# Output-weight split and gate-block splits redistributed over three engines in a fused attention and gating kernel

## What was changed

- The output weights are rounded (woh) on ScalarE ahead of g_t2h, and their remainder (wol) is made by VectorE behind g_t1l, no longer by GpSimd between z22l and the second gl.
- g_t2h, the rounded half of a sum of blocks of w_sg, moves to other memory (byte 20480, which product 0 reads as z11h), and is made once product 0 is done.
- w22l goes from VectorE to GpSimd, behind g_t3l; g_t4l on GpSimd comes behind g_s4l.
- On VectorE, strip_lo(g_s1l) and the first sums come ahead of g_t2l.

```diff
--- before.py
+++ after.py
@@ -210,7 +210,7 @@
         w22l = at("w22l", 101888, SG_W, F32R)
         g_t1 = at("g_t1", 137216, SG_W)
         g_t1l = at("g_t1l", 137216, SG_W, F32R)
-        g_t2h = at("g_t2h", 4096, SG_W, F32R)
+        g_t2h = at("g_t2h", 20480, SG_W, F32R)
         acc = at("acc", 143360, NCH * KD * CH)
         gh = at("gh", 20480, NCH * KD * CH, F32R)
         gl = at("gl", 167936, NCH * KD * CH, F32R)
@@ -707,7 +707,8 @@
             make_gate_t(g_t4, g_t4, g_t2, ALU.subtract)
             pool.wait_ge(g_t_made, 3)
             gate_w_lo(g_t3l, g_t3, g_wh[1], 6)
-            gate_w_lo(g_t4l, g_t4, g_wl[1], 7)
+            pool.wait_ge(g_t1_made, 1)
+            gate_w_lo(w22l, w22, g_wl[0], 5)
 
             def late_z_lo(low, raw_z, s, rounded):
                 pool.wait_ge(g_z_hi, rounded)
@@ -715,6 +716,7 @@
                                    ).then_inc(g_z_late, 1)
 
             late_z_lo(g_s4l, g_s4, 0, 6)
+            gate_w_lo(g_t4l, g_t4, g_wl[1], 7)
 
             def gated_lo(n):
                 pool.wait_ge(gh_done, n + 1)
@@ -723,8 +725,6 @@
 
             gated_lo(0)
             late_z_lo(z22l, z22, 1, 7)
-            pool.wait_ge(out_hi, 1)
-            pool.tensor_tensor(wol[:, :], wow[:, :], woh[:, :].bitcast(F32), ALU.subtract).then_inc(out_lo, 1)
             for n in range(1, len(PARTS)):
                 gated_lo(n)
 
@@ -938,10 +938,12 @@
                         act.wait_ge(g_s_made, 4)
                         gate_strip(1, g_s3)
             act.wait_ge(gate_done, NWIDE * KD)
+            gate_strip(2, g_s1)
+            act.wait_ge(out_in, 16)
+            act.activation(woh[:, :], wow[:, :], ACT.Copy).then_inc(out_hi, 1)
+            act.wait_ge(sg_done, KD)
             act.wait_ge(g_t_made, 2)
             gate_w(g_t2h, g_t2)
-            gate_strip(2, g_s1)
-            act.wait_ge(sg_done, KD)
             act.wait_ge(g_t1_made, 1)
             gate_w(g_wh[0], g_t1)
             gate_w(g_wl[0], w22)
@@ -952,8 +954,6 @@
             act.wait_ge(sg_done, 3 * KD)
             gate_strip(0, g_s4)
             gated_hi(0)
-            act.wait_ge(out_in, 16)
-            act.activation(woh[:, :], wow[:, :], ACT.Copy).then_inc(out_hi, 1)
             act.wait_ge(sg_done, 4 * KD)
             gate_strip(1, z22)
             for n in range(1, len(PARTS)):
@@ -1270,13 +1270,14 @@
             dve.wait_ge(g_t_made, 3)
             dve.wait_ge(gate_done, NWIDE * KD)
             dve.tensor_tensor(g_t1[:, :], w22[:, :], g_t2[:, :], ALU.subtract).then_inc(g_t1_made, 1)
+            strip_lo(g_s1l, g_s1, 2, 5)
+            for n in range(KD):
+                first_sums(n)
             dve.wait_ge(g_t1_made, 1)
             gate_w_lo(g_t2l, g_t2, g_t2h, 3)
-            for n in range(KD):
-                first_sums(n)
-            strip_lo(g_s1l, g_s1, 2, 5)
             gate_w_lo(g_t1l, g_t1, g_wh[0], 4)
-            gate_w_lo(w22l, w22, g_wl[0], 5)
+            dve.wait_ge(out_hi, 1)
+            dve.tensor_tensor(wol[:, :], wow[:, :], woh[:, :].bitcast(F32), ALU.subtract).then_inc(out_lo, 1)
 
 
             for n in range(KD):
@@ -1558,10 +1559,10 @@
             pe.wait_ge(g_w_dve, 2)
             gate_product(4, x2h, g_s1l, g_wh[0], g_t1l, 2 * DM, T)
             pe.wait_ge(g_z_late, 1)
-            pe.wait_ge(g_w_dve, 3)
+            pe.wait_ge(g_w_lo, 4)
             gate_product(5, x2h, g_s4l, g_wl[0], w22l, 0, T)
             pe.wait_ge(g_z_late, 2)
-            pe.wait_ge(g_w_lo, 4)
+            pe.wait_ge(g_w_lo, 5)
             gate_product(6, x2h, z22l, g_wl[1], g_t4l, DM, T)
 
             pe.wait_ge(out_lo, 1)
```

## What the kernel has to compute

```python
def _moe2_ref(x, w_in, g_ln, w_sg, b_sg, w_out):
    h = x @ w_in
    c = np.float32(np.sqrt(2.0 / np.pi))
    h = 0.5 * h * (1.0 + np.tanh(c * (h + 0.044715 * h ** 3)))
    d_ff = h.shape[-1]
    u, v = (h[..., :d_ff // 2], h[..., d_ff // 2:])
    mu = np.mean(v, axis=-1, keepdims=True)
    var = np.mean((v - mu) ** 2, axis=-1, keepdims=True)
    v_n = (v - mu) / np.sqrt(var + 1e-06) * g_ln
    v_s = np.einsum('ts,bsd->btd', w_sg, v_n) + b_sg[None, :, None]
    gated = u * v_s
    return (x + gated @ w_out).astype(np.float32)
```

## Where the time went without the edit

| | |
|---|---|
| time, median of 3 | 371.6 us (370.37 to 372.12) |
| the profiled execution's own time | 370.88 us |
| its span in the profile | 368.9 us |
| PE (TensorE) busy | 349.1 us, 95% |
| DVE (VectorE) busy | 256.2 us, 69% |
| ACT (ScalarE) busy | 176.4 us, 48% |
| POOL (GpSimd) busy | 175.9 us, 48% |
| granted TensorE clock from 285 us on | 1.00 |
| split of 128x2048 on POOL (ul, L677) | 4704 ns, mean of 3 |
| split of 128x1152 on POOL (g_t3l, L692) | 2692 ns |

### One profiled run, no edit

The page is one execution under the profiler, slowest core; times in us unless marked ns, Lnnn a source line. Parts: engine busy times, 40 slices in busy tenths (PEclk is TensorE's granted clock), DMA queues, the critical chain, the costliest instruction groups (busy, mean ns, idle before and its releaser), DMA issues.

```text
span 368.9 us, 6229 instructions
## 1 busy us (share of the span) xinstructions
PE 349.1 (95%) x2496; PEld 307.5 (83%) x2496; DVE 256.2 (69%) x477; ACT 176.4 (48%) x279; POOL 175.9 (48%) x101
## 2 busy tenths in 40 slices
PE   7779879999999999999999999999999999979996
PEld 3667667877799999999988888888888999977885
DVE  3889986899779999998523223325993859996222
ACT  1779998799964335460442325136443523322000
POOL 2475733898869000424529984019200045996000
PEclk9989999999999999999999999999999999999999
DMA  7999959000000000300302226000000300001222
GB/s 254 413 404 407 384 184 356 0 1 2 1 2 0 2 0 0 115 0 2 100 0 59 57 57 258 0 0 2 0 0 2 114 0 2 1 0 59 85 108 93
DMA packets 10685, 32.48 MB, mean 88 GB/s; under 512 B 1312, under 2 KB 2592, under 8 KB 9888
## 3 DMA queue, kind: packets, MB, share of 16 engines
q1 hardware_dynamic: 10656, 32.07, 23.6%
HBM read 28.92 MB, written 3.15 MB: 87 GB/s over the span
## 4 chain that ended last, share of the span: by engine, by line
PE 58%; DVE 18%; ACT 10%; POOL 5%; issue 5%; DMA 1%; SPq 0%; DVEq 0%; ACTq 0%
PE ps L1329 38%; PE ps L1470 4%; PE ps L1471 3%; PE ps L1472 3%; POOL gl L721 3%; ACT probs L741 2%; DVE resid L1129 2%; DVE probs L1002 2%; DVE y L1118 2%; PE ps L1540 2%; PE ps L1539 2%; PE ps L1538 2%; POOL wol L727 2%; PE ps L1348 2%; DMA vt<-v_t 1%
## 5 line engine op out<-in xcount | busy, mean ns | idle before, releaser
L741 ACT ACTIVATE probs<-probs,negmax 128x120 f32<-128x120 f32 x96 | 30.3, 385 | 10.0 <-DVE negmax L1002 10.0
L1129 DVE TENSOR_TENSOR resid<-resid,ps 128x384 f32<-128x384 f32 (+3 forms) x28 | 25.2, 945 | 6.7 <-PE ps L1472 6.7
L1192 DVE SCALAR_TENSOR_TENSOR resid<-ps,resid 128x512 f32<-128x512 f32 x12 | 8.3, 692 | 24.1 <-PE ps L1329 24.1
L1470 PE MATMUL ps<-w1h,x 128*128 128x384 f32 x72 | 24.1, 335 | 0.6 <-issue 0.6
L1470 PE MATMUL ps<-w0h,zh 128*128 128x384 f32 x72 | 24.2, 337 | 0.4 <-DVE t1l L1135 0.4
L1201 DVE BATCH_NORM_STATS2 stats<-vraw 128x6 f32<-128x512 f32 x12 | 8.3, 694 | 22.6 <-ACT vraw L912 22.6
L1319 DVE TENSOR_TENSOR resid<-resid,ps 128x512 f32<-128x512 f32 x12 | 8.2, 687 | 21.6 <-PE ps L1329 21.6
L677 POOL TENSOR_TENSOR ul<-resid,uh 128x2048 fp32r<-128x2048 f32 x3 | 14.1, 4704 | 16.6 <-ACT uh L883 16.6
L1229 DVE SCALAR_TENSOR_TENSOR acc<-ps,gln,acc 128x384 f32<-128x384 f32 (+1 forms) x28 | 18.6, 721 | 4.5 <-PE ps L1540 4.5
L692 POOL TENSOR_TENSOR g_t3l<-g_t,g_wh 128x1152 fp32r<-128x1152 f32 x1 | 2.7, 2692 | 39.2 <-ACT g_wh L896 39.2
L1329 PE MATMUL ps<-gh,woh 128*128 128x512 f32 x48 | 18.8, 391 | 2.8 <-POOL gl L721 2.8
(11 more groups left out here) (212 smaller groups left out, 1174.6 us busy)
## 6 DMA issues: line engine op xcount, KB each, us to landing
vs<-v_win SPq DMA_DIRECT2D x8, 780.0 KB, 8.5
kt<-k_t SPq DMA_DIRECT2D x8, 400.0 KB, 7.0
qs<-q_t SPq DMA_DIRECT2D x8, 384.0 KB, 5.7
vt<-v_t SPq DMA_DIRECT2D x8, 384.0 KB, 6.7
out<-resid SPq DMA_DIRECT2D x12, 256.0 KB, 2.0
t<-w_tokr SPq DMA_DIRECT2D x2, 1152.0 KB, 8.2
raw_in<-w_in SPq DMA_DIRECT2D x8, 256.0 KB, 2.7
g_t<-w_sg SPq DMA_DIRECT2D x3, 576.0 KB, 7.1
```

What stands on the lines that cost most here:

```text
L741: last = act.activation(p, p, ACT.Exp, bias=negmax[s][:, j:j + 1], scale=-1.0)
L1129: dve.tensor_tensor(into, into, ps[:, TOK_BANKS[q][n], 0:CH].unsqueeze(1).broadcast_to([P, len(range(first, end, step)), CH]), ALU.add).th ...
L1192: dve.scalar_tensor_tensor(out=wide_tile(resid, k, c), in0=bank_b(k)[:, 0:WIDE], scalar=0.0, in1=wide_tile(resid, k, c), op0=ALU.max, op1= ...
L1470: pe.matmul(dst, zh_q[:, z], wh_q[:, w], start=j == 0, stop=False)
```

## A guess before measuring

It took TensorE's idle of 2.75 us before the output product as the removable time; with that product starting near 331.15 instead of 332.81, 1.65 us is gained: 371.6 - 1.65 = 369.9 us, range 368.5 to 371.5.

## On the chip

New time over old: 0.9935, so faster.

| | before | after |
|---|---|---|
| time, median of 10 | 371.68 us (370.37 to 372.78) | 369.1 us (368.49 to 371.15) |
| ratio to before, 95% interval | | 0.9935 (0.9913 to 0.9956) |
| profiled execution's own time, span | 370.88, 368.9 us | 371.15, 369.0 us |
| PE (TensorE) busy | 349.1 us | 348.8 us |
| POOL (GpSimd) busy | 175.9 us | 174.3 us |

The kernel is 0.65% faster, about 2.4 us of 371.68, with an interval of 1.6 to 3.2 us. The two spans do not show it: the profiled execution of the changed kernel was the slowest of its ten. It reaches product 0 1.93 us later, in code that the diff does not touch. The two kernels have therefore to be compared from the start of product 0. From there the output product comes 46.70 - 44.93 = 1.77 us earlier.

A forecast was written before the change was run, and what follows sets the result against it.

The forecast's parts named there:

- What bounds the stage: TensorE before the output product: its idle of 2.75 us, ended by the third gl on GpSimd, is about the removable time.
- Whether wol's inputs come in time: VectorE in the first third: inputs are there, and it has g_t2l at about 295.7, 3 us before product 2 starts.
- The give-back: GpSimd's g_t4l behind g_s4l ends near 314.4; the output product starts near 331.15 instead of 332.81, 1.65 us gained.
- The exclusion behind it: VectorE's SBUF-to-SBUF gate multiplies and GpSimd's subtractions seem to exclude each other: first multiply 3.47 us, wol 6.14 against 4.70.
- The way to end slower: g_t4l gets in before the first multiply at 310.2; TensorE stalls 1.9 us at product 5; about 372.6 us.

## Afterwards

### Why the prediction was right in its order of events and short in its sum

**The main cause.** The gain comes from taking the 6.1 us split of the output weights (wol) out of GpSimd's list, where it stood ahead of the second and third gl, for which TensorE waited. (A split is the subtraction that makes the remainder of a rounded matrix.) TensorE's idle before the output product fell from 2.75 to 0.98 us, and the output product starts 44.93 us after product 0, where it was 46.70. With wol alone put back on GpSimd, the idle was 3.59 us and the kernel took 373.62 us, ratio to before 1.0056 (1.003 to 1.0082): without this move the rest of the diff, the earlier rounding of the output weights included, makes the kernel slower.

**What bounds the stage.** The prediction took the idle of 2.75 us as all that could be won. The trace agrees: in the kernel that kept wol on VectorE and put the two gate splits back, nothing of the idle was left, and the output product came 2.69 us earlier than before (44.01 for 46.70). The times do not: that kernel was 4.1 us faster than before, with an interval of 2.9 to 5.2 us that lies wholly above 2.75.

**Whether wol's inputs come in time.** It said that VectorE would have g_t2l about 9.6 us after product 0 starts, 3 us ahead of product 2. It ended at 297.51 - 288.04 = 9.5 us. The new place of wol on VectorE costs nothing: it takes 2.28 us and VectorE waits 1.34 us for TensorE right behind it.

**The give-back.** It said that only 1.65 of the 2.75 us would come, because g_t4l behind g_s4l is held up by the first gate multiply, pushes gl 0 and z22l back, and with them the second multiply. These steps came out (microseconds from the start of product 0):

| ends | predicted | after |
|---|---|---|
| g_t4l | 28.3 | 28.3 |
| first gl | 31.8 | 31.8 |
| z22l | 35.3 | 35.2 |
| second multiply | 37.0 | 36.9 |
| second gl | 42.0 | 42.0 |
| 512-element multiply | 42.6 | 42.5 |
| third gl | 44.9 | 44.8 |
| output product starts | 45.0 | 44.9 |

The gain in the trace is 1.77 us for 1.65. With the two splits put back where they had been (w22l on VectorE, g_t4l ahead of g_s4l), the output product came another 0.92 us earlier and the kernel took 367.85 us, ratio to before 0.9891 (0.9859 to 0.9923). g_t4l behind g_s4l is thus the part of the diff that takes back a third of what could be won (0.92 of 2.69 us). w22l on GpSimd cost nothing, as g_s4l behind it started no later (20.60 us after product 0 for 20.59).

**The exclusion behind it.** That VectorE's multiplies and GpSimd's subtractions exclude each other was read from durations alone. Two kernels show it. With g_s4l and g_t4l filled with zeros and not computed, the first multiply took 1.76 us instead of 3.47. With a further subtraction started on GpSimd 0.25 us behind wol, wol took its 2.29 us and the subtraction 4.60 us, where splits of its size took 2.69. The Trainium skill says the same in "SBUF — State Buffer", section "Who interferes with whom": a VectorE instruction with two SBUF inputs contends with a GpSimd instruction that reads SBUF, not with one that only writes it. The trace agrees on both halves, as the multiply ran over GpSimd's memset in its undisturbed 1.76 us.

**The way to end slower.** It said that g_t4l might get in ahead of the first multiply and stall product 5 by 1.9 us, for 372.6 us. This did not happen: g_s4l ends at 312.15 us, the waiting multiply ends 1.61 us later, and g_t4l is the one that is stretched, to 4.23 us.

**Where it was short.** The prediction said 369.9 us and the median is 369.1 us. It put 1.65 us as the whole gain, the idle priced by its length alone; the ratio gives 2.4 us, with an interval of 1.6 to 3.2. As the forecast was 0.46% faster and the measured gain is 0.65% (0.44% to 0.87%), it was close to a coin toss on which side of 0.5% the time would fall. For this kernel alone the trace's 1.77 us lies in the interval, and scatter could explain the rest. The other kernels speak against scatter alone:

| against the kernel before, us | start of the output product in the trace | measured, by the ratio |
|---|---|---|
| the change | -1.77 | -2.4 (-3.2 to -1.6) |
| the two gate splits put back | -2.69 | -4.1 (-5.2 to -2.9) |
| wol alone put back | +0.84, and 2.8 more behind it at the lower clock | +2.1 (+1.1 to +3.1) |
| wol put back, idle filled with matmuls | +0.91 | 0.0 (-0.8 to +0.8) |
| before, idle filled with matmuls | +0.04 | -0.8 (-1.9 to +0.3) |

Every measured value is 0.6 to 1.6 us lower than the trace has it. All five are taken against the kernel before, in three sessions. Its profiled execution (370.88 us) was faster than its medians (371.49 to 372.1 us), so it seems to lose something like 1 us on average that its one trace does not show. With wol alone put back the low clock may also not have come in every execution, as only one was profiled.

A cause that fits is that the idle costs more than its own length. With wol back on GpSimd, TensorE idled 3.59 us and then ran at a granted clock of 0.50, the lower level of 1.2 GHz, for about 6 us. With filling matmuls in that idle, the output product began no earlier (47.61 for 47.54 us after product 0), but the clock stayed at 1.00 and the ratio to before went from 1.0056 to 1.000. The Trainium skill, in "TensorE: Matmul & The Clock Gate", section "Why this matters for your kernels", warns that idle gaps between bursts of matmuls bring the lower clock back; the trace of that kernel agrees. The granted clock averaged over each whole execution, and then over the executions, points the same way for the kernel before: 0.989 and 0.990 in its two sessions, 0.991 to 0.993 in the kernels whose idle was short or filled, 0.988 with wol alone put back. But this mean is not tied to the stretch behind the idle. Whether the 2.75 us before the change cost clock in some executions therefore stays open: the profiled one shows 1.00 behind it, and with filling matmuls there the ratio was 0.9978 (0.9948 to 1.0008), which would fit 0.8 us and also none.

### What to carry to other kernels

When work is moved off a queue that the critical engine waits for, read the engine's idle first: here it bounded how much earlier the next product could start, but its price was more than its length where the clock fell behind it. What is moved in the other direction has to be looked at instruction by instruction. Between VectorE and GpSimd, put two-input SBUF operations where the other engine reads PSUM or idles: g_t4l cost nothing at 302 us, beside sums from PSUM, and 0.9 us at 312 us, beside a gate multiply. Compare two traces from a common event inside them, not by their spans, when an untouched stage scatters by more than the effect.

### What the runs showed of the hardware that was not expected

- An idle of TensorE between two bursts was followed by about 6 us at a granted clock of 0.50 when it was 3.59 us long (one profiled execution; it had begun to fall while TensorE was still idle), and by an undisturbed clock of 1.00 after 2.75, 1.13 and 0.98 us (one profiled execution each). The 15 filling matmuls that kept the clock made the kernel faster by 0.56% (2.1 us by the ratios), though they do no useful work.
- When both wait, VectorE got in between two GpSimd instructions: the multiply that waited for g_s4l (end at 312.15 us) ended at 313.76, and g_t4l, next in GpSimd's list, was the one stretched, from 2.7 to 4.23 us. wol on GpSimd was stretched from 4.70 to 6.14 us in the same way.
- A GpSimd memset of 128x1152 (1.06 us) and a two-input VectorE multiply ran at once, with 1.76 us for the multiply; a GpSimd subtraction of the same size and the two-input wol did not (4.60 us for the subtraction).
- The sums that VectorE takes from PSUM did not lengthen beside GpSimd's subtractions: 12 of them took 7.98 us in the kernel before and in the kernel after, though GpSimd's work beside them differs.
